# LSH attention with two feed-forward layers: mask marks, q/k loads and emptying of transpose banks in another order

### Which function is being tuned?

```python
q_bits = (einsum('bhsd,dk->bhsk', q, proj) > 0)       # the same for k
q_bucket = sum(q_bits * 2 ** arange(6), axis=-1)
mask = q_bucket[:, :, :, None] == k_bucket[:, :, None, :]
scores = where(mask, (1 / sqrt(64)) * q @ k.T, -1e9)
attn = exp(scores - max(scores)); attn = attn / (sum(attn) + 1e-09)
x = (attn @ v)                                         # heads joined: 1536 x 512
h = maximum(maximum(x @ w1, x @ w2), x @ w3)           # 1536 x 768
x = h @ w_out                                          # 1536 x 512
h = x @ w_in2                                          # 1536 x 2048
out = (h * (1 / (1 + exp(-1.702 * h)))) @ w_out2
```

### What does the change do?

Four things move. (1) SyncE issues the q and k loads of the next pair after the marks of the current one, not before its other placements. (2) GpSimd makes the marks in `st` 3, between `norm(3n-1)` and `norm(3n)`, and no longer in `st` 2 after `norm(3n+1)`. (3) The two halves of tile 3n-1 change engines: VectorE copies half 0 and ScalarE half 1, and ScalarE does it after `exp_tile(3n+2)`, where it copied half 0 before it. (4) VectorE computes the low part of x before the reciprocals of the sums and the mask bits, no longer after them.

```diff
             for p in range(1, PAIRS):
                 for m in (2 * p, 2 * p + 1):
-                    if p + 1 < PAIRS:
-                        load_qk(m + 2)
                     place_hi(m)
                     place_lo(m)
                 for m in (2 * p, 2 * p + 1):
                     place_marks(m)
+                if p + 1 < PAIRS:
+                    for m in (2 * p + 2, 2 * p + 3):
+                        load_qk(m)
                 if p >= 2:
                     load_v(p)
@@ GpSimd, group loop
                 if n > 0:
                     norm(3 * n - 1)
                 if n < GROUPS:
+                    if st == 3 and p + 1 < PAIRS:
+                        mark(p + 1)
                     norm(3 * n)
                     norm(3 * n + 1)
-                    if st == 2 and p + 1 < PAIRS:
-                        mark(p + 1)
@@ ScalarE, group loop
                 if n > 0:
                     copy_turned(3 * n - 2, 1)
-                    copy_turned(3 * n - 1, 0)
                 if n < GROUPS:
                     exp_tile(3 * n + 2)
+                if n > 0:
+                    copy_turned(3 * n - 1, 1)
@@ VectorE, group loop (copy_turned there now takes half 0 only)
                 if n > 0:
-                    copy_turned(3 * n - 3, 0)
+                    copy_turned(3 * n - 3)
                     invert_sums(3 * n - 1, 1)
                 if n < GROUPS:
                     row_max(3 * n + 1)
+                if n >= 4 and n % 2 == 0:
+                    x_lo_unit(n // 2 - 2)
                 if n < GROUPS:
                     invert_sums(3 * n, 2)
                     if st == 2 and p + 1 < PAIRS:
                         make_bits(("bits", p + 1), slice(0, P))
-                if n >= 4 and n % 2 == 0:
-                    x_lo_unit(n // 2 - 2)
-                if n < GROUPS:
                     row_max(3 * n + 2)
                 if n > 0:
-                    copy_turned(3 * n - 1, 1)
+                    copy_turned(3 * n - 1)
```

More of the change, by code:

```diff
@@ L645, in invert_sums, with copy_turned @@
                 dve.reciprocal(inv[:, cols], guarded[:, cols]).then_inc(inv_ready, 1)
-            def copy_turned(i, j):
+            def copy_turned(i):
                 u, s = i // NT, i % NT
-                dve.wait_ge(*filled(("probs", i, j)))
+                dve.wait_ge(*filled(("probs", i, 0)))
                 if u >= 2:
                     dve.wait_ge(unit_out, u - 1)
-                dve.tensor_copy(probs_t[u % 2][:, s // TH, ts(j, TH), ts(s % TH, P)],
-                                bank(("probs", i, j))[:, 0:HALF].rearrange("p (c q) -> p c q", c=TH)
-                                ).then_inc(bank_emptied(("probs", i, j)), 1)
+                dve.tensor_copy(probs_t[u % 2][:, s // TH, 0:TH, ts(s % TH, P)],
+                                bank(("probs", i, 0))[:, 0:HALF].rearrange("p (c q) -> p c q", c=TH)
+                                ).then_inc(bank_emptied(("probs", i, 0)), 1)
             def x_lo_unit(u):
```

### What does the profiler show before the change?

One profiled execution on the slowest core, in us unless ns is written; L12 is line 12 of the kernel. 1 busy time (PEld: TensorE's weight loads), 2 busy tenths in 40 slices (PEclk: granted clock), 3 DMA queues, 4 the chain that ended last, 5 costly groups with the idle time before them and its releaser, 6 DMA issues.

```text
span 710.1 us, 11658 instructions
## 1 busy us (share of the span) xinstructions
PE 695.7 (98%) x4066; PEld 610.0 (86%) x4066; DVE 292.2 (41%) x551; ACT 271.4 (38%) x574; POOL 339.4 (48%) x322
## 2 busy tenths in 40 slices
PE   6899999999999999999999999999999999999997
PEld 4677777776777799999999999999999989999996
DVE  5677676676777222241222331322222232222222
ACT  3777777877877311111111112222222232222222
POOL 4655755656647335234543435344444444444441
PEclk9999999999999999999999999999999999999999
DMA  4845736637452211113321112222222142122202
GB/s 105 184 106 139 171 89 142 161 94 163 109 140 63 59 45 47 43 29 105 90 64 47 44 40 83 63 60 60 73 64 69 44 149 75 59 63 70 64 25 89
DMA packets 84774, 60.16 MB, mean 85 GB/s; under 512 B 29952, under 2 KB 73728, under 8 KB 84736
## 3 DMA queue, kind: packets, MB, share of 16 engines
q1 hardware_dynamic: 84416, 59.66, 31.5%
q10 hardware_dynamic: 320, 0.01, 0.0%
HBM read 38.80 MB, written 3.15 MB: 59 GB/s over the span
## 4 chain that ended last, share of the span: by engine, by line
PE 94%; DMA 2%; DVE 2%; SPq 1%; issue 1%; ACT 1%; POOL 0%; ACTq 0%; POOLq 0%
PE psO L840 9%; PE psS L818 9%; PE psR L826 9%; PE psS L886 8%; PE psS L888 8%; PE psS L887 8%; PE psR L886 7%; PE psR L888 7%; PE psR L887 7%; PE psS L960 4%; PE psS L961 4%; PE psS L959 4%; PE psR L787 1%; PE psO L961 1%; PE psO L960 1%; PE psR L960 1%
## 5 line engine op out<-in xcount | busy, mean ns | idle before, releaser
L364 POOL TENSOR_SCALAR w_hi<-w_raw 128x512 fp32r<-128x512 f32 (+3 forms) x103 | 76.6, 744 | 257.5 <-PE psO L961 128.9
L440 POOL TENSOR_TENSOR w_lo<-w_raw,w_hi 128x512 fp32r<-128x512 f32 (+2 forms) x83 | 137.2, 1653 | 6.9
L389 POOL TENSOR_SCALAR probs<-probs,inv 128x768 f32<-128x768 f32 x96 | 86.2, 906 | 81.5 <-DVE inv L645 80.6
L749 DVE TENSOR_TENSOR probs_t<-psR,probs_t 128x384 f32<-128x384 f32 x64 | 35.7, 557 | 183.7 <-ACT probs_t L597 183.7
L597 ACT ACTIVATE probs_t<-psR 128x384 f32<-128x384 f32 x64 | 31.5, 492 | 188.7 <-PE psR L888 188.7
L634 DVE TENSOR_REDUCE neg_max<-psS 128x1 f32<-128x768 f32 x96 | 91.6, 956 | 22.0 <-PE psS L818 17.6
L886 PE MATMUL psS<-x_hi,w_hi 128*128 128x384 f32 x288 | 96.4, 335 | 0.0
L888 PE MATMUL psS<-x_hi,w_lo 128*128 128x384 f32 x288 | 96.2, 334 | 0.0
L887 PE MATMUL psS<-x_lo,w_hi 128*128 128x384 f32 x288 | 96.2, 334 | 0.0
L503 ACT ACTIVATE probs<-psS,neg_max 128x768 f32<-128x768 f32 x96 | 86.4, 900 | 13.7 <-DVE neg_max L634 13.7
L886 PE MATMUL psR<-x_hi,w_hi 128*128 128x384 f32 x256 | 85.9, 336 | 0.5 <-POOL w_lo L440 0.5
(11 more groups left out here) (112 smaller groups left out, 1151.7 us busy)
## 6 DMA issues: line engine op xcount, KB each, us to landing
w_raw<-in_moe_w SPq DMA_DIRECT2D x36, 256.0 KB, 3.5
w_raw<-in_moe_w_in SPq DMA_DIRECT2D x32, 256.0 KB, 2.6
w_raw<-in_moe_w_out SPq DMA_DIRECT2D x32, 256.0 KB, 2.6
h_lo<-w_hi SPq DMA_DIRECT2D x22, 192.0 KB, 3.6
h_hi<-w_hi SPq DMA_DIRECT2D x18, 192.0 KB, 3.7
w_raw<-in_q SPq DMA_DIRECT2D x16, 192.0 KB, 3.4
w_raw<-in_k SPq DMA_DIRECT2D x16, 192.0 KB, 4.2
v_raw<-in_v SPq DMA_DIRECT2D x16, 192.0 KB, 2.6
```

The costliest lines, as they stand in the source:

```text
L364: return pool.tensor_scalar(dst, src, 1.0, 1.0, ALU.mult, ALU.mult)
L389: pool.tensor_scalar(probs[i % PROBS][:, :], probs[i % PROBS][:, :], inv[:, i % 6:i % 6 + 1], 1.0, ALU.mult, ALU.mult).then_inc(probs_norm ...
L440: pool.tensor_tensor(w_lo[par][:, c0:c1], w_raw[par][:, c0:c1], f32(w_hi[par][:, c0:c1]), ALU.subtract).then_inc(done, 1)
```

### What were the times without the change?

| what | value |
|---|---|
| median of 3 runs | 709.57 us (708.88 to 712.08) |
| profiled execution | 712.08 us, span 710.1 us |
| granted TensorE clock | 0.997 of full speed |
| PE busy | 695.7 us (98%) |
| PE weight loads busy | 610.0 us (86%) |
| GpSimd busy | 339.4 us (48%) |
| VectorE busy | 292.2 us (41%) |
| ScalarE busy | 271.4 us (38%) |
| PE share of the chain that ended last | 94% |

### What was expected?

TensorE, busy without gaps through attention, was taken as the bound. Waits for ring bank, marks and k summed as 709.6 + 12 + 14 + 9 = about 744 us; predicted 742 us, range 724 to 756 us.

### Did it help?

New time over old: 1.0483, so slower.

The changed kernel takes 743.46 us (median of 4 runs, 743.0 to 746.83) against 709.27 us (median of 4 runs of the kernel before; the table above has 3 of them): slower by 4.8%, ratio 1.0483 with a 95% interval of 1.0443 to 1.0524. The profiled execution took 740.88 us (span 738.9 us) at a mean granted TensorE clock of 0.999; the other runs had 0.993 to 0.998. The profiled one is thus a little quicker than the median, and Why comes back to that.

What follows compares the result with a forecast made beforehand.

Steps and rivals of the forecast that it cites:

- Moving work between idle stretches of the other engines gains nothing.: Attention part: TensorE is busy in nearly every slice, so moving other engines' work gains nothing; no size of its own.
- The ring bank: Last half transpose: ScalarE empties its bank after the exponential; TensorE waits about 0.5 us in some 24 groups, 12 us.
- The marks: Next pair's first score step: marks, made after the normalization, land late; 2 us, seven times, 14 us.
- k: Transposes reading q and k: loads behind eight mark transfers, k lands at 132 us; wait 1.5 us, six times, 9 us.

### Why was the prediction right?

Forecast were 742 us, within 724 to 756, and slower with a chance of 0.92; measured were 743.46 us. The main cause is what was named: TensorE, which had run through attention without gaps, is made to wait in three places. These are a PSUM bank of the ring of three through which the transposed probabilities leave, the marks (the mask rows that eight small transfers add to the operands of a pair), and the load of k. From one pair of heads to the next it took 31.8 us instead of 27.4. The steps one by one:

**"Moving work between idle stretches of the other engines gains nothing."** Right. With the copies exchanged and nothing else, the exponential that the copy no longer precedes started, in the group looked at, 1.98 us after the scores that it reads had been begun, where it had been 2.06 us: it still waited for the row maximum. No run showed a gain to set against the waits.

**The ring bank, forecast at 0.5 us in some 24 groups, 12 us.** Right in mechanism, a little high in size. With the two half copies exchanged and ScalarE's put behind the exponential, and nothing else, the kernel took 722.8 us, 13.1 us more (ratio 1.0178), with 30 waits of the transposes for that copy and about 0.4 us per group. With the same exchange but ScalarE's copy in front of the exponential it took 711.0 us, not to be told from 711.0 us before. So the order on ScalarE is the cause, not the engine. The changed kernel itself has 23 of these waits, each of which makes its group 0.4 to 0.5 us longer: 9 to 10 us. What makes it costly is that the bank is needed again one score step later, while the copy now has a whole maximum, exponential and accumulator read ahead of it.

**The marks, forecast at 2 us in seven pairs, 14 us.** The wait was right, its price was not. The forecast counted to the start of the first score step, with TensorE already 0.5 us later by the wait for the bank. But only the second half of that step reads the marks, and it stands 0.4 us behind the start. In the changed kernel the wait made the group 1.4 to 1.5 us longer, not 2. With only the marks moved, TensorE stood idle 1.7 us in front of that half in each of seven pairs, and each pair took 2.0 us longer; but the kernel took 732.5 us, 22.7 us more than before. The 8.7 us beyond seven times 2.0 are the clock, which the sum did not have. Behind some of these waits the granted clock averaged 0.72 over 6 us, TensorE being at 1.2 GHz for a part of it, and the same instructions took 5.90 instead of 4.32 us. That the idling did this was shown by filling it: eight matmuls of no use in front of each of the seven steps brought the time from 1.0321 to 1.0189 of the kernel before (732.5 and 723.9 us, on two chips) and the mean clock up from 0.984-0.991 to 0.998-1.0, with the marks just as late. A small part of this may be chance, since the profiled run without the filler also had a slow stretch of 4 us at the start of the kernel, where neither edit acts. The Trainium skill, "TensorE: Matmul & The Clock Gate", section "HAM oscillation — how this bites in real kernels", describes the like for a kernel whose bursts of matmuls are parted by waits on a DMA: the next burst starts at half the clock. The waits of its example last about 3 to 5 us. These traces agree in kind, but already with gaps of 1.7 us, and only behind three of seven.

**k, forecast at 1.5 us in six pairs, 9 us.** Right in size, and mostly for the reason given. In the changed kernel TensorE waited 1.45 to 1.61 us for k in five pairs and 2.59 us in the sixth, about 10 us. Its transfer took 3.4 to 3.5 us from the start of its issue in the five and 4.5 us in the sixth; the forecast had 4.2 for all. With only the loads put behind the marks the time rose by 3.4 us (ratio 1.0044) and k was late in three pairs by at most 1.0 us. With the marks late as well it was late in five of six by 1.5 to 3.1 us. So most of the wait is late marks handed on through a queue that issues in order; a part is the queue position itself, which the forecast did not separate.

**The fourth edit was left out of the sum, and hardly matters.** The low part of x before the reciprocals and before the third row maximum delays that maximum in some groups. In the last pair, where TensorE has neither marks nor k to wait for, two groups took 7.11 us in the changed kernel against 6.85 us with the copies alone, 0.5 us together. The groups with the mask bits took 7.66 and 7.65 us, no difference. This was read from the two traces and not run by itself.

**How the terms add up.** The forecast's terms give 744.6 us, and it was set at 742. In the trace of the changed kernel they come to 9 to 10 us for the bank, about 10 for the marks and 10 to 11 for k, with the half microsecond above about 31 us, where 35 were summed. That fits the profiled run: no stretch behind a wait was slow in it, and its span of 738.9 us is about 31 us over the spans of the kernel before at full clock (707.5 to 708.1 us). The 2 to 3 us from there to the median are most likely the clock, since they go with lower clocks (744.8 us span at 0.993); that was not traced. So the forecast came within 2 us partly by luck: the bank and the marks were summed some 6 us too high, k 1 to 2 us too low, and the clock was missing.

The edits by themselves do not add up to the whole. Marks and loads moved together cost 28.2 us, the copies 13.1 us, a sum of 41.3 us; the whole change cost 34.2. In company there are 23 waits for the bank and not 30, since the first group of a pair has none behind its wait for the marks, as forecast. TensorE also stands idle only 1.2 to 1.4 us for the marks, where it was 1.7 us without the bank waits; most likely it comes to them later. And the clock fell less: 0.993 to 0.999 over the runs of the changed kernel, 0.988 to 0.995 with marks and loads alone. Why it fell less was not tested.

### What carries over to other kernels?

Where one engine is busy all the time, a reorder of the others is judged by deadlines alone: for each buffer that this engine refills and each transfer that it needs, compare when it gets there with when the new order delivers. Copies that free a small ring belong in front of long operations in an in-order engine, and transfers that are needed next in front of those that can wait, and whatever feeds such a queue late makes everything behind it late as well. A wait of the matmul engine can cost more than its length: seven waits of 1.7 us cost 22.7 us here. Where it can't be removed, see whether the clock in the stretch behind it fell.

### What did the hardware show?

A gap of 1.7 us in an otherwise full stream of matmuls was followed by a lower clock in three pairs and not in the other four of the same run; with only the marks moved, two slow stretches between neighbouring pairs cost 1.6 us each (31.0 us from pair to pair instead of 29.4), almost the length of the wait again, while the copies' 30 gaps of 0.2 to 0.4 us left the clock at 0.999 to 1.0. Matmuls of no use in the gap paid for themselves: with 56 of them the kernel took 1.0189 instead of 1.0321 of the time before, about 9 us less.

A small transfer is far from free. From the start of its issue to landing, one of 18 KB took 2.01 us and one of 192 KB 3.45 us, and each small one held the queue for 0.71 to 0.79 us. The Trainium skill, "DMA: Bandwidth & Descriptors", section "Rules for kernel authors", says that transfers under 64 KB pay mostly overhead; the two numbers agree with it, since a tenth of the bytes took over half of the time. Eight of the small ones kept their queue for 6 us.
